# Two-layer mixture of experts behind a long convolution: gather indices read from the routing table, first-layer destinations computed at once, per-pair column copies dropped

## The chip, the cores and the metric

The kernel runs on one core of one Trainium2 chip. The time is that of the whole program on the device, in microseconds (us), the median of several executions. The core has five engines that run side by side and meet only at semaphores: PE (TensorE: matmuls and transposes), DVE (VectorE), ACT (ScalarE), POOL (GpSimd, which here also issues the indirect transfers) and SP (which issues the plain transfers).

## The reference, cut to what matters

```python
# x, v: (2, 11456, 128); N = 2*11456 = 22912 tokens, D = 128, E = 8 experts, F = 1024
u = x * v                                   # long convolution with a learned filter, by FFT
y = irfft(rfft(u, n=2*S) * rfft(h_filt, n=2*S))[:, :S]
x = (x * y).reshape(N, D)
# _moe_ref: first layer
logits = x @ w_gate;  expert_idx = argmax(logits);  gate_w = softmax(logits)[expert_idx]
out[mask] = gate_w * (relu(x[mask] @ w1[e]) @ w2[e])          # for each expert e, mask = its tokens
# _moe2_ref: second layer, on the first one's output, the same with one more factor
out[mask] = gate_w * sigmoid(x @ w_output_gate)[mask, e] * (relu(x[mask] @ w1[e]) @ w2[e])
```

Every token goes through exactly one of eight experts in each layer, so the rows have to be sorted by expert, run through two matrix products, and put back.

## The kernel before, in words

The program is a row of blocks with a barrier of all engines between them.

1. A filter stage and the convolution (64 channel pairs) leave the product `big` in SBUF, 180 columns of 128 tokens.
2. `gating` runs over 18 chunks of 10 columns. For each it computes the first layer's logits, picks the expert (`top1`), marks it in `member`, scales the tokens by their gate and writes them to DRAM as rows of `token_rows`. A row has W = 129 numbers: 128 of the token, and behind them the token's destination, the number of its row in the final output. Empty rows carry NOWHERE (2 to the 20th) there.
3. `route` (tag "a", and later "b" for the second layer) counts tokens per expert, gives each token a slot, and inverts that map by matmuls into PSUM bank 4: slot to source row. The result is copied to the integer table `pick` (L937), 128 partitions by 196 columns. A pair of tiles is 256 slots, so two columns of `pick`; there are 97 pairs, each with one expert (`expert_at`).
4. `mixture` (tag "a" or "b") runs over the 97 pairs. Its work is written out by hand for each engine in a function `body(i)`, and `skewed` runs it as three plain bodies, a hardware loop of two bodies per turn, and some plain bodies at the end. r is i mod 2 and names the buffer.

In `mixture`, with the engine's own order in each body:

- DVE: `indices(i+2)` copies two columns of `pick` to a small tile `idx` (L1179); `stage_w2(i)` copies the expert's second weights (L1184); `keep_hidden` four times, the low part of the relu (L1197); in between `keep_x(i+1)`, the low part of the turned tokens (L1189), and a copy of their destination column from the gathered rows into `dest` (L1191). In the odd bodies of layer a, `choose` follows: the second layer's gate and expert for four tiles, by `top1` (L596 to L619), L1210, and the rows for `slot_rows` (L1214, L1216).
- POOL: `gather(i+2)`, two indirect transfers of 128 rows (L1029), which wait for `idx` and for `x_kept`; then in layer a `split_w2(i)`, a subtraction over 128x1024 (L1004), which waits for DVE's L1184. In layer b `split_w2` runs on DVE and POOL has `scatter(i-2)` (L1039) in its place.
- PE: `layer1(i)` (24 matmuls, waits for `x_kept`), `turn(i+1)` (L1066), `turn_rows(i-2)` (L1103 in a, L1106 in b; in a it waits for `choose`'s `rows_ready`), `layer2(i-1)` (24 matmuls).
- ACT: the copy of the product (L1149), two copies of the first weights (L1130), four relus (L1156), the copy of the turned tokens (L1135), and in a the exponential of `choose` (L1163).

`x_kept` is what PE's next `layer1` waits for. It is given by the last instruction of `keep_x`, which before is the copy L1191, not the subtraction L1189. `stage_w2(i)` also waits until PE is through `layer2(i-2)`, that is, until PE stands at `layer1(i)`.

## Time and profile before

| | before |
|---|---|
| median of 3 runs | 2470.09 us (2468.71 to 2472.24) |
| span of the profiled execution | 2468.3 us |
| PE busy | 2256.1 us (91%) |
| DVE busy | 2061.0 us (83%) |
| POOL busy | 1627.7 us (66%) |
| ACT busy | 1229.4 us (50%) |
| mean granted TensorE clock | 0.951 of full |

The profiled execution's own time is its span, 2468.3 us; the median of the runs is 1.8 us above it. By the trace, the filter and the convolution take the first 778 us or so, gating runs to about 885 us, the first route to 985 us, mixture a to 1731 us, the second route to 1845 us and mixture b to the end. The page's shares are means over all of these. In mixture a an engine can be busy without working: an instruction that waits for something inside the engine counts as busy, and this shows only in its duration beside that of its like.

### The profile page before, as it was taken

To read this page: it belongs to the slowest core of one execution; us is meant where nothing else is said; L and a number is where in the kernel's file an instruction comes from. 1 tells how busy PE (TensorE), PEld (TensorE's weight loads), DVE (VectorE), ACT (ScalarE), POOL (GpSimd) and SP (SyncE) were. 2 spreads that over 40 slices of the span, in tenths; PEclk is the share of its full clock that TensorE was granted. 3 is DMA by queue.
4 is the path that set the end of the run, shared out by engine and by line. 5 is a ranking of instruction groups with operands and counts; after the bars stand their busy time and mean duration, and the time that the engine had idled before them with its cause. 6 is when DMAs were issued, how large, how long until landed. Compare 5 with 4: busy or idle time off the path is not lost. (4 is left out here: it accounts for less than half of the span.)

```text
span 2468.3 us, 57352 instructions
## 1 busy us (share of the span) xinstructions
PE 2256.1 (91%) x15678; PEld 2080.7 (84%) x15678; DVE 2061.0 (83%) x4493; ACT 1229.4 (50%) x2380; POOL 1627.7 (66%) x1678
## 2 busy tenths in 40 slices
PE   7999999999998939888888888889399999999998
PEld 5888888888887938888888888888379999999998
DVE  3888888888885789799999999999887777777775
ACT  2111111111111239666666666665487777777775
POOL 1999999999993140655555555555306777777776
PEclk8999999999997559999999999999699999999999
DMA  3111111111111250111111111112401111111111
GB/s 101 49 48 54 48 51 51 48 54 48 50 42 53 107 179 1 31 35 34 34 34 34 34 34 38 35 35 32 145 3 36 40 42 42 43 41 43 41 42 28
DMA packets 95438, 119.52 MB, mean 48 GB/s; under 512 B 14640, under 2 KB 81203, under 8 KB 95284
## 3 DMA queue, kind: packets, MB, share of 16 engines
q1 hardware_dynamic: 76788, 81.81, 11.0%
q0 software_dynamic: 18624, 37.40, 7.0%
q8 instruction: 12, 0.20, 0.0%
q14 instruction: 14, 0.11, 0.0%
HBM read 82.51 MB, written 37.55 MB: 49 GB/s over the span
## 5 line engine op out<-in xcount | busy, mean ns | idle before, releaser
L1029 POOL DMA_INDIRECT xg_a<-token_rows,idx_a x194 | 185.2, 955 | 386.9 <-DVE idx_a L1179 352.9
L322 ACT ACTIVATE uparts<-us 128x540 fp32r<-128x540 f32 x64 | 41.9, 654 | 589.9 <-PE bank L351 492.6
L1039 POOL DMA_INDIRECT out<-orow,idx x194 | 257.8, 1329 | 98.6 <-DVE idx L1240 51.1
L1029 POOL DMA_INDIRECT xg_b<-slot_rows,idx_b x194 | 191.1, 985 | 149.0 <-DVE idx_b L1179 90.8
L1071 PE MATMUL bank<-xt_a,w1s_a 128*128 128x256 f32 x776 | 225.3, 290 | 56.7 <-DVE dest L1191 56.6
L1197 DVE SCALAR_TENSOR_TENSOR ht_a<-bank,ht_a 128x512 fp32r<-128x512 f32 x388 | 248.1, 679 | 4.5 <-ACT ht_a L1156 4.4
L1197 DVE SCALAR_TENSOR_TENSOR ht_b<-bank,ht_b 128x512 fp32r<-128x512 f32 x388 | 248.3, 681 | 0.7 <-ACT ht_b L1156 0.6
L414 DVE TENSOR_TENSOR tmp<-bank,consts 90x512 f32<-90x512 f32 (+1 forms) x320 | 197.3, 616 | 52.6 <-POOL yb L498 39.5
L1004 POOL TENSOR_TENSOR w2s_a<-w_whole,w2s_a 128x1024 fp32r<-128x1024 f32 x97 | 232.9, 2401 | 7.6 <-DVE w2s_a L1184 5.6
L1071 PE MATMUL bank<-ht_a,w2s_a 128*128 128x256 f32 x776 | 228.2, 294 | 0.0
L1071 PE MATMUL bank<-ht_b,w2s_b 128*128 128x256 f32 x776 | 227.2, 293 | 0.0
L497 POOL TENSOR_TENSOR side<-tmp 90x256 f32<-90x256 f32 (+1 forms) x320 | 213.1, 666 | 18.0 <-DVE tmp L416 13.7
L1071 PE MATMUL bank<-xt_b,w1s_b 128*128 128x256 f32 x776 | 220.9, 285 | 2.5 <-DVE dest L1191 2.5
L1073 PE MATMUL bank<-xt_b,w1s_b 128*128 128x256 f32 x776 | 220.8, 284 | 0.0
L1073 PE MATMUL bank<-xt_a,w1s_a 128*128 128x256 f32 x776 | 220.7, 284 | 0.0
L1072 PE MATMUL bank<-xt_b,w1s_b 128*128 128x256 f32 x776 | 220.7, 284 | 0.0
L1072 PE MATMUL bank<-xt_a,w1s_a 128*128 128x256 f32 x776 | 220.4, 284 | 0.0
L1072 PE MATMUL bank<-ht_a,w2s_a 128*128 128x256 f32 x776 | 219.3, 283 | 0.0
L1073 PE MATMUL bank<-ht_a,w2s_a 128*128 128x256 f32 x776 | 219.2, 282 | 0.0
L1073 PE MATMUL bank<-ht_b,w2s_b 128*128 128x256 f32 x776 | 219.2, 282 | 0.0
L1072 PE MATMUL bank<-ht_b,w2s_b 128*128 128x256 f32 x776 | 218.9, 282 | 0.0
L1156 ACT ACTIVATE ht_b<-bank 128x512 fp32r<-128x512 f32 x388 | 210.4, 599 | 8.4 <-PE bank L1073 3.4
(195 smaller groups left out, 7654.9 us busy)
## 6 DMA issues: line engine op xcount, KB each, us to landing
slot_rows<-srow SPq DMA_DIRECT2D x49, 258.0 KB
token_rows<-arow SPq DMA_DIRECT2D x18, 645.0 KB, 2.9
us<-xc SPq DMA_DIRECT2D x64, 180.0 KB, 2.4
vs<-vc SPq DMA_DIRECT2D x64, 180.0 KB, 2.3
xe<-xc SPq DMA_DIRECT2D x64, 180.0 KB, 2.3
raw_a<-w1a SPq DMA_DIRECT2D x8, 512.0 KB, 6.7
w_whole<-w2a SPq DMA_DIRECT2D x8, 512.0 KB, 7.5
raw_b<-w1b SPq DMA_DIRECT2D x8, 512.0 KB, 6.4
```

The lines of the kernel that those rows point to most:

```text
L322: nc.scalar.activation(uparts[:, r, 0].rearrange("p s n -> p (s n)"), us[:, r].rearrange("p s n -> p (s n)"), ACT.Copy).then_inc(u_hi, 1)
L414: nc.vector.tensor_tensor(a.rearrange("p (a n) -> p a n", n=n), v, cos.unsqueeze(1).broadcast_to(shape), ALU.mult)
L497: nc.gpsimd.tensor_tensor(dst[0], a[:, 0:h], b[:, h:2 * h], re_op)
L1004: ops.tensor_tensor(w2s[:, r, 1, :], w2_whole[:, bass.ds(at, FF)], w2s[:, r, 0, :].bitcast(F32), ALU.subtract).then_inc(w2_staged, 1)
L1029: nc.gpsimd.indirect_dma_start(xg[:, 2 * r + c, :], None, source, bass.IndirectOffsetOnAxis(ap=idx[:, 2 * r + c:2 * r + c + 1].bitcast(U32 ...
L1039: nc.gpsimd.indirect_dma_start(target, bass.IndirectOffsetOnAxis(ap=idx2[:, 2 * r + c:2 * r + c + 1].bitcast(U32), axis=0), orow[:, 2 * r ...
L1071: pe.matmul(o, w[0], x[0], start=start, stop=False)
L1072: pe.matmul(o, w[0], x[1], start=False, stop=False)
L1073: return pe.matmul(o, w[1], x[0], start=False, stop=stop)
L1156: nc.scalar.activation(ht[:, r, 0, 512 * b:512 * b + 512], bank[:, b, :], ACT.Relu).then_inc(hid_hi, 1)
L1197: nc.vector.scalar_tensor_tensor(ht[:, r, 1, cols], bank[:, b, :], 0.0, ht[:, r, 0, cols].bitcast(F32), ALU.max, ALU.subtract).then_inc(hi ...
```

## The change

Three things are changed.

- POOL's gathers take their row numbers from `pick` itself, so `indices`, the tile `idx` and its semaphore are gone in both layers. The column of `pick` then has to be a constant of the instruction, so POOL's bodies in `mixture` are written out one by one (100 of them in each layer) in place of the hardware loop. The other engines keep their loops.
- `dest` of the first layer is computed in `route` from the same PSUM bank, by four instructions over all 196 columns. `keep_x` in layer a has no copy any more, and `x_kept` comes from its subtraction. Layer b keeps the copy.
- `token_rows` and the tiles `arow` and `xg_a` lose the 129th column (rows of 512 bytes and not 516), and gating loses the copy L735.

```diff
--- before.py
+++ after.py
@@ -128,7 +128,7 @@
         def sem(name):
             return ctx.enter_context(nc.semaphore(name))
 
-        token_rows = nc.dram_tensor("token_rows", (1 + B * N, W), F32, kind="Internal").ap()
+        token_rows = nc.dram_tensor("token_rows", (1 + B * N, D), F32, kind="Internal").ap()
         slot_rows = nc.dram_tensor("slot_rows", (1 + Q * P, W), F32, kind="Internal").ap()
 
         bank = ctx.enter_context(nc.psum_tensor("bank", [P, 8, 512], F32))
@@ -649,13 +649,13 @@
 
         return (NG * r + g) % 2
 
-    ac, arow = sb("ac", [P, 2, CH, D], stack=stack), sb("arow", [P, 2, CH, W], stack=stack)
+    ac, arow = sb("ac", [P, 2, CH, D], stack=stack), sb("arow", [P, 2, CH, D], stack=stack)
     at = sb("at", [P, 2, 4 * P], stack=stack)
     t = top1_tables(sb, "c", stack, CH, E)
     with nc.Block() as block:
         @block.sync
         def _(sp):
-            sp.dma_start(token_rows[0:1, :], const("padding")).then_inc(padding_out, 16)
+            sp.dma_start(token_rows[0:1, :], const("padding")[:, 0:D]).then_inc(padding_out, 16)
             rows = token_rows[1:, :].rearrange("(b p n) d -> p b n d", b=B, n=N2)
             per = N2 // CH
             for c in range(NCH):
@@ -730,10 +730,9 @@
                     const("dest")[:, bass.ds(c * CH, CH)].unsqueeze(2).broadcast_to([P, CH, E]), NOWHERE,
                     t["one"], ALU.is_lt, ALU.mult)
                 wait(dve, rows_out[r], 16 * half)
-                nc.vector.tensor_tensor(arow[:, r, 0:SPLIT, 0:D], tokens(c * CH, SPLIT),
-                                        g[:, 0:SPLIT].unsqueeze(2).broadcast_to([P, SPLIT, D]), ALU.mult)
-                nc.vector.tensor_copy(arow[:, r, :, D:W],
-                                      const("dest")[:, bass.ds(c * CH, CH)].unsqueeze(2)).then_inc(rows_ready, 1)
+                nc.vector.tensor_tensor(arow[:, r, 0:SPLIT, :], tokens(c * CH, SPLIT),
+                                        g[:, 0:SPLIT].unsqueeze(2).broadcast_to([P, SPLIT, D]),
+                                        ALU.mult).then_inc(rows_ready, 1)
 
             def stage(c, r):
 
@@ -762,7 +761,7 @@
                 pool.wait_ge(gate_ready, c + 1)
                 wait(pool, rows_out[r], 16 * half)
                 pool.sem_inc(issued, 1)
-                nc.gpsimd.tensor_tensor(arow[:, r, SPLIT:CH, 0:D], tokens(c * CH + SPLIT, CH - SPLIT),
+                nc.gpsimd.tensor_tensor(arow[:, r, SPLIT:CH, :], tokens(c * CH + SPLIT, CH - SPLIT),
                                         t["g"][:, SPLIT:CH].unsqueeze(2).broadcast_to([P, CH - SPLIT, D]),
                                         ALU.mult).then_inc(rest_ready, 1)
 
@@ -934,7 +933,14 @@
             link(V.tensor_reduce(ex_f[:, :], cmp[:, :, :], AX, ALU.add))
             V.tensor_scalar(expert_at[:, :], ex_f[:, :], float(E - 1), float(FF), ALU.min, ALU.mult)
             dve.wait_ge(used, NSTEP)
-            V.tensor_copy(pick[:, :], bank[:, 4, 0:Q])
+            at = bank[:, 4, 0:Q]
+            V.tensor_copy(pick[:, :], at)
+            if tag == "a":
+                far, late = cols["slot_f"], cols["row_f"]
+                V.tensor_scalar(far[:, :], at, 0.5, NOWHERE + 1.0, ALU.is_lt, ALU.mult)
+                link(V.tensor_scalar(late[:, :], at, N + 0.5, float(S - N), ALU.is_gt, ALU.mult))
+                link(V.scalar_tensor_tensor(far[:, :], at, -1.0, far[:, :], ALU.add, ALU.add))
+                V.tensor_tensor(dest[:, :], far[:, :], late[:, :], ALU.add)
 
 
 def mixture(nc, sem, sb, stack, tag, bank, weights, const, gate_s, member, pick, dest, expert_at, source,
@@ -946,20 +952,20 @@
 
     first = tag == "a"
     w1_parts, w2_whole = weights
-    names = ("idx", "turned", "x_hi", "x_kept", "w1_staged", "w2_hi", "w2_staged", "hid_done", "hid_hi", "hid_lo",
+    names = ("turned", "x_hi", "x_kept", "w1_staged", "w2_hi", "w2_staged", "hid_done", "hid_hi", "hid_lo",
              "y_done", "y_kept", "rows_turned", "shifted", "exped", "chain", "rows", "idx2", "issued",
              "padding")
-    (idx_ready, turned, x_hi, x_kept, w1_staged, w2_hi, w2_staged, hid_done, hid_hi, hid_lo, y_done, y_kept,
+    (turned, x_hi, x_kept, w1_staged, w2_hi, w2_staged, hid_done, hid_hi, hid_lo, y_done, y_kept,
      rows_turned, shifted, exped, chain, rows_ready, idx2_ready, issued, padding_out) = (
         sem(f"m_{n}_{tag}") for n in names)
     rows_in = [sem(f"rows_in{r}_{tag}") for r in range(2)]
-    xg = sb(f"xg_{tag}", [P, 4, W], stack=stack)
+    wide = D if first else W
+    xg = sb(f"xg_{tag}", [P, 4, wide], stack=stack)
     xt = sb(f"xt_{tag}", [P, 2, 2, 256], F32R, stack=stack)
     w1s = sb(f"w1s_{tag}", [P, 2, 2, FF], F32R, stack=stack)
     w2s = sb(f"w2s_{tag}", [P, 2, 2, FF], F32R, stack=stack)
     ht = sb(f"ht_{tag}", [P, 2, 2, FC * 256], F32R, stack=stack)
     yt = sb(f"yt_{tag}", [P, 2, 256], stack=stack)
-    idx = sb(f"idx_{tag}", [P, 4], I32, stack=stack)
     if first:
         rows_out = sem("rows_out_a")
         srow = sb("srow", [P, 4, W], stack=stack)
@@ -1022,13 +1028,12 @@
         @block.gpsimd
         def _(pool):
             def gather(g, half, r):
-                pool.wait_ge(idx_ready, g + 1)
                 wait(pool, x_kept, g - 1)
                 pool.sem_inc(issued, 1)
                 for c in range(2):
                     nc.gpsimd.indirect_dma_start(
                         xg[:, 2 * r + c, :], None, source,
-                        bass.IndirectOffsetOnAxis(ap=idx[:, 2 * r + c:2 * r + c + 1].bitcast(U32), axis=0),
+                        bass.IndirectOffsetOnAxis(ap=pick[:, 2 * g + c:2 * g + c + 1].bitcast(U32), axis=0),
                     ).then_inc(rows_in[r], 16)
 
             def scatter(g, r):
@@ -1052,7 +1057,8 @@
                 if not first and on(i, 2):
                     scatter(i - 2, r)
 
-            skewed(pool, body)
+            for i in range(STEPS):
+                body(i, i // 2, i % 2)
             if not first:
                 for r in range(2):
                     pool.wait_ge(rows_out[r], 32 * ((pairs + 1 - r) // 2))
@@ -1174,10 +1180,6 @@
         def _(dve):
             ch = Chain(dve, chain, TOP1_LINKS_EXTRA)
 
-            def indices(g, half, r):
-                wait(dve, rows_in[r], 32 * half)
-                nc.vector.tensor_copy(idx[:, 2 * r:2 * r + 2], pick[:, bass.ds(2 * g, 2)]).then_inc(idx_ready, 1)
-
             def stage_w2(g, r):
                 at = expert(dve, g)
                 wait(dve, y_done, g - 1)
@@ -1186,10 +1188,12 @@
 
             def keep_x(g, r):
                 dve.wait_ge(x_hi, g + 1)
-                nc.vector.tensor_tensor(xt[:, r, 1, :], bank[:, 4, 0:256], xt[:, r, 0, :].bitcast(F32),
-                                        ALU.subtract)
-                nc.vector.tensor_copy(dest[:, bass.ds(2 * g, 2)].unsqueeze(2),
-                                      xg[:, 2 * r:2 * r + 2, D:W]).then_inc(x_kept, 1)
+                ins = nc.vector.tensor_tensor(xt[:, r, 1, :], bank[:, 4, 0:256], xt[:, r, 0, :].bitcast(F32),
+                                              ALU.subtract)
+                if not first:
+                    ins = nc.vector.tensor_copy(dest[:, bass.ds(2 * g, 2)].unsqueeze(2),
+                                                xg[:, 2 * r:2 * r + 2, D:W])
+                ins.then_inc(x_kept, 1)
 
             def keep_hidden(g, r, b):
                 dve.wait_ge(hid_hi, 4 * g + b + 1)
@@ -1215,15 +1219,9 @@
                                         gate.unsqueeze(2).broadcast_to([P, 4, D]), ALU.mult)
                 nc.vector.tensor_copy(srow[:, :, D:W], to.unsqueeze(2)).then_inc(rows_ready, 1)
 
-            if first and pairs < T2:
-                nc.vector.memset(dest[:, 2 * pairs:2 * T2], NOWHERE)
-            indices(0, 0, 0)
-            indices(1, 0, 1)
             keep_x(0, 0)
 
             def body(i, half, r):
-                if on(i, -2):
-                    indices(i + 2, half + 1, r)
                 if on(i, 0):
                     stage_w2(i, r)
                     if not first:
```

The order of DVE's instructions in the odd body of mixture a, from the body's start to `choose`, in the kernel before (`w2s_a` is the staged second weights, `ht_a` the hidden tile, `xt_a` the turned tokens):

```order
L1179 COPY idx_a<-pick 128x2
L995 ISA
L995 TENSOR_LOAD expert_at
L995 ISA x2
L119 REGISTER_ALU
L1184 ISA
L1184 TENSOR_SCALAR w2s_a<-w_whole 128x1024
```

and of the changed one:

```order
L1001 TENSOR_LOAD expert_at
L1001 ISA x2
L119 REGISTER_ALU
L1186 ISA
L1186 TENSOR_SCALAR w2s_a<-w_whole 128x1024
```

The copy ahead of the staging is gone; the staging is now DVE's first instruction of the body. Further on in the same body, before:

```order
L1189 TENSOR_TENSOR xt_a<-bank,xt_a 128x256
L1191 ISA
L1191 COPY dest<-xg_a 128x2
L1195 REGISTER_ALU
L1197 SCALAR_TENSOR_TENSOR ht_a<-bank,ht_a 128x512
L596 TENSOR_SCALAR sh_a<-bank 128x4x8
```

and now:

```order
L1190 REGISTER_ALU
L1191 TENSOR_TENSOR xt_a<-bank,xt_a 128x256
L1199 REGISTER_ALU
L1201 SCALAR_TENSOR_TENSOR ht_a<-bank,ht_a 128x512
L596 TENSOR_SCALAR sh_a<-bank 128x4x8
```

The subtraction is followed at once by the hidden tile's last part, and the signal that PE waits for comes one instruction earlier.

POOL in mixture a, one body of the loop before, with the semaphores that each instruction waits for:

```order
L119 REGISTER_ALU [waits m_idx_a]
L1029 DMA xg_a<-token_rows,idx_a 128x129 [waits m_x_kept_a]
L1029 DMA xg_a<-token_rows,idx_a 128x129
L995 ISA
L995 TENSOR_LOAD expert_at
L995 ISA x2
L119 REGISTER_ALU [waits m_w2_hi_a]
L1004 ISA [waits m_y_done_a]
L1004 TENSOR_TENSOR w2s_a<-w_whole,w2s_a 128x1024
```

and one body of the written-out row now:

```order
L1034 DMA xg_a<-token_rows,pick 128x128 [waits m_x_kept_a]
L1034 DMA xg_a<-token_rows,pick 128x128
L1001 TENSOR_LOAD expert_at
L1001 ISA x2
L1010 ISA [waits m_w2_hi_a,m_y_done_a]
L1010 TENSOR_TENSOR w2s_a<-w_whole,w2s_a 128x1024
```

The gathers no longer wait for DVE's copy, only for the buffer; what follows them on POOL is unchanged, and the order holds 815 rows for POOL where it held 205.

## Rows read from the trace of the kernel before

**Rows 1.** Windows: busy time by engine, steady stretches of mixture a and b.

```profile
core 0: us, PE busy (x) PEld busy (x) DVE busy (x) ACT busy (x) POOL busy (x), PEclk, DMA share, GB/s
1019.00:1705.00 686.00, 604.79 (x4862) 585.03 (x4861) 646.95 (x1531) 422.52 (x765) 387.82 (x270) 1.00 0.16 35
1845.00:2462.00 617.00, 604.08 (x5044) 602.67 (x5044) 476.48 (x971) 476.00 (x873) 448.93 (x388) 0.99 0.16 40
```

**Rows 2.** Waits in mixture a: waiter, awaited, us in total, times, longest.

```profile
PE bank L1071 <- DVE dest L1191: 56.6, 46, 1.5
PE bank L1103 <- DVE srow L1216: 26.9, 47, 0.7
```

**Rows 3.** Timeline of DVE, one odd and one even body: start, duration, instruction.

```profile
1300.67 1.84 DVE L1179 COPY idx_a<-pick 128x2 int32 x1
1302.42 0.68 DVE L1184 TENSOR_SCALAR w2s_a<-w_whole 128x1024 fp32r x1
...
1305.15 2.88 DVE L1191 COPY dest<-xg_a 128x2 f32 x1
...
1308.55 0.17 DVE L596 TENSOR_SCALAR sh_a<-bank 128x32 f32<-128x32 f32 x1
...
1312.04 0.16 DVE L1179 COPY idx_a<-pick 128x2 int32 x1
1312.49 0.69 DVE L1184 TENSOR_SCALAR w2s_a<-w_whole 128x1024 fp32r x1 [0.30 <-issue]
...
1323.79 0.17 DVE L596 TENSOR_SCALAR sh_a<-bank 128x32 f32<-128x32 f32 x1
```

**Rows 4.** Timeline of POOL, same stretch.

```profile
1300.06 2.42 POOL L1004 TENSOR_TENSOR w2s_a<-w_whole,w2s_a 128x1024 fp32r<-128x1024 f32 x1
...
1305.62 2.38 POOL L1004 TENSOR_TENSOR w2s_a<-w_whole,w2s_a 128x1024 fp32r<-128x1024 f32 x1
...
1314.33 0.95 POOL L1029 DMA_INDIRECT xg_a<-token_rows,idx_a  x1 [0.30 <-issue]
1315.30 2.42 POOL L1004 TENSOR_TENSOR w2s_a<-w_whole,w2s_a 128x1024 fp32r<-128x1024 f32 x1
```

**Rows 5.** Timeline of PE and ACT, same odd body and the start of the next.

```profile
1300.41 0.28 PE L1071 MATMUL bank<-xt_a,w1s_a 128*128 128x256 f32 x1
...
1303.98 0.38 ACT L1135 ACTIVATE xt_a<-bank 128x256 fp32r<-128x256 f32 x1
...
1306.75 0.28 PE L1073 MATMUL bank<-ht_a,w2s_a 128*128 128x256 f32 x1
...
1308.26 0.38 PE L1071 MATMUL bank<-xt_a,w1s_a 128*128 128x256 f32 x1 [1.23 <-DVE dest L1191]
```

**Rows 6.** Timeline of DVE, last bodies of mixture a, where no indices are left to copy.

```profile
1705.03 0.17 DVE L596 TENSOR_SCALAR sh_a<-bank 128x32 f32<-128x32 f32 x1
...
1712.42 2.33 DVE L1184 TENSOR_SCALAR w2s_a<-w_whole 128x1024 fp32r x1
...
1717.98 0.17 DVE L596 TENSOR_SCALAR sh_a<-bank 128x32 f32<-128x32 f32 x1
```

**Rows 7.** Timeline of PE in mixture b, one body to the next.

```profile
2103.47 0.38 PE L1066 MATMUL bank<-consts,xg_b 128*128 128x128 f32 x2
...
2109.67 0.38 PE L1066 MATMUL bank<-consts,xg_b 128*128 128x128 f32 x2
```

**Rows 8.** Timeline of POOL in mixture b, scatters of two bodies.

```profile
2102.02 1.82 POOL L1039 DMA_INDIRECT out<-orow,idx  x1 [0.30 <-issue]
...
2107.32 1.36 POOL L1039 DMA_INDIRECT out<-orow,idx  x1 [0.92 <-DVE idx L1240]
```

**Rows 9.** Timeline from the first route into mixture a.

```profile
984.22 0.36 DVE L937 CAST pick<-bank 128x196 int32<-128x196 f32 x1 [0.58 <-PE bank L843]
...
986.01 1.13 POOL L1029 DMA_INDIRECT xg_a<-token_rows,idx_a  x1 [73.97 <-DVE idx_a L1179]
```

**Rows 10.** The copy L735 of gating: count, ns least/median/most.

```profile
L735 DVE COPY arow<-consts x18: 161/165/1016, 779.1 to 880.9; 128x10 f32 x14, 128x10 f32<-128x10 f32 x4
```

## The prediction

> **What bounds the kernel now.** I read the table of busy time by windows first, then the waits, then the timelines of one pair of bodies. In the steady stretch of mixture a (1019 to 1705 us) DVE is busy 646.95 of 686 us and PE 604.79; in mixture b PE is busy 604.08 of 617 and DVE only 476.48 [rows 1]. So b is bound by PE, and a by something that keeps both short of full. The waits name it: in a, PE waits 46 times for DVE's column copy L1191 (56.6 us, 1.23 each) and 47 times for `srow`, the end of `choose` (26.9 us, 0.57 each) [rows 2]. Both are DVE being late, once each in a pair of bodies.
>
> The timeline shows why DVE is late. A pair of bodies, from one `choose` to the next, takes 1323.79 - 1308.55 = 15.24 us [rows 3]. In it the copy of two indices per partition takes 1.84 us in the odd body and 0.16 in the even one, and the copy of two destinations 2.88 us [rows 3]. These long ones end with POOL's subtraction L1004: 1300.67 + 1.84 = 1302.51 beside 1300.06 + 2.42 = 1302.48, and 1305.15 + 2.88 = 1308.03 beside 1305.62 + 2.38 = 1308.00 [rows 3, 4]. A small copy on DVE is held until POOL's subtraction is over; at 0.16 it has met none. The second is the one that hurts: `x_kept` hangs on it, and PE starts its next `layer1` only at 1308.26 after a wait of 1.23 [rows 5].
>
> The Trainium skill (SBUF — State Buffer, "Who interferes with whom") says that DVE and GpSimd share one pair of ports, that a DVE copy or tensor_scalar from SBUF to SBUF in a two-port mode takes the pair for the whole instruction, and that whoever comes second is blocked until the other is done. By that rule the two ends that coincide are the trace agreeing. It also speaks against this change, since DVE's staging L1184 is a tensor_scalar of that kind and would be held where the copy ahead of it was held; this is the first rival below.
>
> **The change part by part, mixture a.** What goes from DVE in a pair: the odd index copy, 1302.42 - 1300.67 = 1.75 us from start to start; the odd destination copy, 2.88 less the 0.08 or so by which neighbours overlap (the index copy's 1.84 took 1.75 of the line), 2.80; and an index and a destination copy of 0.16 in the even body, which by the same overlap are worth about 0.07 each [rows 3]. Sum 4.69, which leaves DVE 15.24 - 4.69 = 10.55 us of work in a pair.
>
> PE's own need is more than that, so it becomes the bound. An odd body runs without a wait from 1300.41 to the last matmul's start at 1306.75, and one spacing of about 0.12 later (6.34 us over the body's 48 matmuls and the transposes between) the next body could begin: 6.46 us, or 12.92 a pair [rows 5]. The end of mixture a gives the same from another side. There the indices have run out, L1179 is not issued, and from `choose` to `choose` it takes 1717.98 - 1705.03 = 12.95 us, although L1184 was held there (2.33 us in place of 0.69) [rows 3, 6]. A lower bound is b's body, 2109.67 - 2103.47 = 6.20, or 12.40 a pair [rows 7]; b has a smaller transpose in the place of L1103, so a will not quite reach it. The upper bound is today's 15.24. I take 12.92.
>
> Is everything else in time at that pace? Count from PE's start P of an odd `layer1`, P = 1300.41. DVE's L1184 waits for PE to stand there, so it starts at P. ACT has the turned tokens at 1304.36, P + 3.95 [rows 5]; DVE's subtraction takes some 0.4 more, so `x_kept` is given at about P + 4.35, two microseconds before PE needs it at P + 6.46. Then the last part of the hidden tile (0.6; 1308.03 to 1308.55 in the row), and `choose` from about P + 4.95 for 1312.04 - 1308.55 = 3.49 us, to P + 8.45 [rows 3]. PE needs it after the even body's 24 matmuls (2.9) and the transposes of the tokens (0.2), at P + 9.56, so the 0.57 waits go too, with 1.1 us to spare. The even L1184 starts 0.45 later, as today (1312.04 to 1312.49), at P + 8.9, and ends at P + 9.5.
>
> POOL's subtraction moves. Today gather and subtraction of the even body come in this order behind the index copy: the gather is held until 1312.04, so the subtraction starts at 1315.30, 2.1 us behind the end of L1184, and lies over the next odd body's first copy [rows 3, 4]. Afterwards the gathers need only `x_kept` (P + 4.3) and are through at about P + 6.9 (two times 0.95 + 0.30 [rows 4]), the even subtraction starts at P + 9.5 and ends at P + 11.9, a microsecond before DVE's next L1184 at P + 12.92. The following gathers run from there to P + 14.5, and the odd subtraction to P + 16.9, which is 4.0 us into the next odd body and again before its `choose` at 4.95. So no DVE instruction of the copying kind should lie beside it. Gathers themselves are stretched when DVE is in large SBUF work: in b the scatter takes 1.82 us at one place and 1.36 at another [rows 8]. Here that could cost one gather 0.7 us, and 4.0 becomes 4.7: still before 4.95, but this is the thinnest margin.
>
> 686 us at 15.24 are 45 pairs, so the term is 45 x (15.24 - 12.92) = 104.4 us less. Its bounds are 45 x 2.84 = 128 and 0. The first bodies before 1019 us and the last pair may give a microsecond or two; I count none.
>
> **The other parts.** Gating loses 18 copies L735. The median is 0.165 us, the most 1.016 [rows 10], beside POOL's multiplication. By the same overlap they are worth 0.07 each if DVE's chain sets the pace there, 1.3 us; between 0 (hidden behind PE and ACT) and 18 x 0.165 = 3. I take 1. The route of a gains four instructions over 128x196 behind the cast of `pick`, which takes 0.36 [rows 9]: 4 x 0.36 = 1.4 us, on the path, since the barrier waits for DVE. Against it the first gather no longer waits for index copies, some 0.3 of the 1.79 from 984.22 to 986.01 [rows 9]. Together +1.1, between 0 and 2. In b the same 0.3 at the start is gained.
>
> Mixture b is bound by PE today and stays so; the index copies there cost DVE 0.07 each in its idle time. POOL is close to its limit there, though: its only idle stretch above the usual 0.30 is 0.92 in a pair [rows 8], so 0.62 of 12.40 us is free. Its instructions are the same, with fewer register instructions between. That the code is written out once and not looped should cost nothing, but no long straight run of POOL is in this trace; bounds: nothing (or a little less, as register instructions go) and, as the first gather of all took 1.13 in place of 0.95 [rows 4, 9], 0.18 on each of 4 transfers a body, 0.72, less the free 0.31, so +0.41 x 97 = 40 us. I take 0, the nearer row being the plain repeated transfers.
>
> Rows of 512 in place of 516 bytes I cost at nothing: the DMA engines are busy 0.16 of that stretch [rows 1], and a gather issued at P + 4.3 is for the body after next, some ten microseconds later. If they mattered it would be to the good.
>
> Sum, against the profiled execution: 2468.3 - 104.4 - 1 + 1.1 - 0.3 = 2363.7. The median of the runs stood 1.8 above the span, so 2365.
>
> **The rivals.**
>
> *The held time moves to L1184.* For it: at 1712.42 it did just that, 1.64 us more than its 0.69 [rows 6]. Against it: that one still met a subtraction started late by an index copy, and even so the pair took 12.95. With one held L1184 DVE needs 10.55 + 1.64 = 12.2, hidden; with both held 13.8, so the gain is 45 x 1.4 = 63 us, 2407. The same if the odd subtraction slides beyond P + 4.95 and holds parts of `choose`. Chance 15%, from 2375 to 2435.
>
> *Nothing changes hands*: all 4.4 us of holding (1.68 + 2.72) reappear on other DVE instructions, and only the issue of four small copies goes, 45 x 0.29 = 13 us, 2457. The end of a speaks against it [rows 6]. 4%.
>
> *Slower than before: written-out POOL code.* If straight code costs POOL x us more on each of its transfers, b becomes POOL-bound: per body 4x - 0.31. That exceeds the gain from 4x - 0.31 > 103 / 97, x > 0.34 us, twice the 0.18 of the one slow first gather. At x = 0.4, b costs 97 x 1.29 = 125 and the time is 2490. 4%.
>
> *Better*: a reaches b's pace, 12.40: 2365 - 45 x 0.52 = 2342. 6%.
>
> **How the numbers follow.** Forecast with its own range of 2353 to 2378: 71%. Held L1184: 15%. Better: 6%. All reappears: 4%. Slower: 4%. The range for eight in ten takes the forecast, most of the better case and the first half of the held case: 2345 to 2405. What can be told from no change is about 0.2%, 5 us. Faster 0.95 (a little of the fourth and fifth case is within 5 us), same 0.01, slower 0.04.
>
> **What would show it.** In the changed profile: PE's waits for DVE in mixture a gone or under 5 us; `choose` to `choose` 12.9; DVE busy in the steady stretch about 0.82 of it, PE 0.98; L1184's successor at 0.69 in nearly all of its 97; POOL's subtraction starting right behind it in the even bodies; mixture b still 6.2 a body and no PE wait for gathers. Wrong would be: a long staging instruction or long small ones inside `choose`, a pair at 13.5 or more, or PE waiting for `xg_b` in b.

## The result, and the profile after

The changed kernel takes 2363.68 us (median of 4 runs, 2361.86 to 2363.98) where the one before took 2471.16 in the same comparison. The ratio is 0.956, with a 95% interval of 0.9547 to 0.9574: 107 us less. The span of its profiled execution is 2361.7 us, 106.6 less than before. The forecast was 2365, with a range of 2345 to 2405.

Two stretches of the windows of the changed kernel, the steady ones of mixture a and of mixture b; the columns are those of [rows 1]:

```profile
core 0: us, PE busy (x) PEld busy (x) DVE busy (x) ACT busy (x) POOL busy (x), PEclk, DMA share, GB/s
...
1019.00:1600.00 581.00, 581.00 (x4859) 581.00 (x4859) 451.11 (x1348) 426.67 (x765) 401.96 (x271) 1.00 0.15 41
1740.00:2355.00 615.00, 604.05 (x5044) 602.64 (x5044) 471.76 (x873) 475.88 (x873) 447.59 (x388) 0.99 0.16 40
```

In this stretch of mixture a the trace has PE busy for all of 581 us, where it was busy for 604.79 of 686; DVE's busy share fell from 0.94 to 0.78 [rows 1]. Mixture b is as it was. PE's waits in all of mixture a:

```profile
PE bank L1072 <- DMA xg_a<-token_rows,pick: 6.8, 1, 6.8
PE bank L1077 <- DVE xt_a L1191: 2.7, 2, 1.7
PE bank L1109 <- DVE srow L1220: 0.7, 1, 0.7
PE bank L1109 <- ACT yt_a L1155: 0.5, 1, 0.5
```

The 46 and 47 waits of [rows 2], 83.5 us, are gone but for the fill at the start and the end of the mixture. One pair of bodies on DVE (L1186 is the staging, L1191 the subtraction after which `x_kept` is given, L596 and L601 in `choose`):

```profile
1301.05 0.18 DVE L596 TENSOR_SCALAR sh_a<-bank 128x32 f32<-128x32 f32 x1
...
1304.49 0.16 DVE L1220 COPY srow<-dest 128x4 f32 x1
1304.81 0.69 DVE L1186 TENSOR_SCALAR w2s_a<-w_whole 128x1024 fp32r x1 [0.16 <-issue]
...
1309.35 0.70 DVE L1186 TENSOR_SCALAR w2s_a<-w_whole 128x1024 fp32r x1 [1.12 <-PE bank L1079]
1311.10 1.89 DVE L1201 SCALAR_TENSOR_TENSOR ht_a<-bank,ht_a 128x512 fp32r<-128x512 f32 x3 [1.05 <-ACT ht_a L1162]
1313.03 0.42 DVE L1191 TENSOR_TENSOR xt_a<-bank,xt_a 128x256 fp32r<-128x256 f32 x1
...
1313.97 0.18 DVE L596 TENSOR_SCALAR sh_a<-bank 128x32 f32<-128x32 f32 x1
```

From `choose` to `choose` it takes 1313.97 - 1301.05 = 12.92 us, where it took 15.24 [rows 3]. DVE now waits for PE (1.12) and for ACT (1.05) in each pair; before, it waited for nobody but was held. POOL in the same stretch:

```profile
1305.79 2.41 POOL L1010 TENSOR_TENSOR w2s_a<-w_whole,w2s_a 128x1024 fp32r<-128x1024 f32 x1 [2.26 <-DVE w2s_a L1186]
1308.34 0.95 POOL L1034 DMA_INDIRECT xg_a<-token_rows,pick  x1
1309.60 1.26 POOL L1034 DMA_INDIRECT xg_a<-token_rows,pick  x1 [0.30 <-issue]
1310.89 2.40 POOL L1010 TENSOR_TENSOR w2s_a<-w_whole,w2s_a 128x1024 fp32r<-128x1024 f32 x1
```

The first subtraction starts 0.29 us behind the end of the even staging (1305.50) and ends at 1308.20, 1.15 us before the next staging. The second ends at 1313.29, 0.68 before `choose`. Neither lies over a DVE instruction that it could hold: all 97 stagings of the layer took between 0.685 and 0.762 us. From here on the staging is DVE's copy of the second weights, and an instruction is held when it takes longer than its like while POOL is at work.

### The profile page after: what moved, and what is told of

The parts are those of the page before. It is cut to its first block and busy times, and to the rows that moved or that the text cites. A ratio compares the mean times of both kernels' runs of the same rounds, so it can differ in the third digit from the quotient of the medians.

```text
span 2361.7 us, 55985 instructions
## 1 busy us (share of the span) xinstructions
PE 2230.4 (94%) x15678; PEld 2075.8 (88%) x15678; DVE 1851.1 (78%) x4187; ACT 1233.8 (52%) x2380; POOL 1638.6 (69%) x1677
## 5 line engine op out<-in xcount | busy, mean ns | idle before, releaser
L1034 POOL DMA_INDIRECT xg_a<-token_rows,pick x194 | 200.1, 1031 | 161.9 <-issue 109.5
L1034 POOL DMA_INDIRECT xg_b<-slot_rows,pick x194 | 190.4, 981 | 147.2 <-SPq L1013 80.9
L497 POOL TENSOR_TENSOR side<-tmp 90x256 f32<-90x256 f32 (+1 forms) x320 | 212.3, 664 | 18.0 <-DVE tmp L416 13.5
```

Of the source, the lines that this page charges most:

```text
L497: nc.gpsimd.tensor_tensor(dst[0], a[:, 0:h], b[:, h:2 * h], re_op)
L1034: nc.gpsimd.indirect_dma_start(xg[:, 2 * r + c, :], None, source, bass.IndirectOffsetOnAxis(ap=pick[:, 2 * g + c:2 * g + c + 1].bitcast(U3 ...
```

## The experiments

Pairs are the time from one `choose` or one staging to the same in the next pair, in the steady part of mixture a. Each ratio is against the kernel before as it ran in the same comparison. L601 is the first instruction of `choose` that reads two operands from SBUF; alone it takes 0.19 us, a small copy 0.16 and the staging 0.69.

| kernel | median us | ratio, 95% interval | pair us | held on DVE, with its whole duration in us |
|---|---|---|---|---|
| before | 2471 | 1 | 15.24 | index copy 1.84, destination copy 2.88 |
| destinations only | 2411.71 | 0.9764 (0.9749 to 0.9779) | 13.97 | index copy 1.91, L601 1.71 |
| pick only | 2376.65 | 0.9623 (0.9608 to 0.9637) | 13.29 | destination copies 0.97 and 1.27 |
| written out only | 2466.65 | 0.9981 (0.9971 to 0.999) | 15.19 | index copy 1.85, destination copy 2.83 |
| copies as reductions | 2389.60 | 0.9675 (0.966 to 0.9689) | 13.49 | staging 2.32, L601 1.22 |
| changed, again | 2363.37 | 0.9566 (0.9553 to 0.9579) | 12.92 | none |
| changed, wide rows | 2364.49 | 0.9571 (0.9558 to 0.9584) | 12.92 | none |
| pick and reduction | 2362.71 | 0.9563 (0.955 to 0.9576) | 12.92 | none |
| destinations late | 2362.84 | 0.9563 (0.9549 to 0.9576) | 12.9 | none |
| changed, gathers late | 2464.99 | 0.9976 (0.9967 to 0.9986) | 15.15 | staging 1.5 or 3.0, L601 1.7 to 2.2 |
| changed, even gathers late | 2421.81 | 0.9802 (0.9786 to 0.9819) | 14.19 | staging 3.03, L601 1.28 |
| changed, odd gathers late | 2363.70 | 0.9567 (0.9551 to 0.9583) | 12.91 | L601 0.96 |

### One half: destinations only

```diff
 # route, tag "a": the four instructions that compute dest, as in the change
 # keep_x, layer a
-                nc.vector.tensor_copy(dest[:, bass.ds(2 * g, 2)].unsqueeze(2), xg[:, 2 * r:2 * r + 2, D:W])
```

> The kernel before with the destinations of layer a computed in its route and the per-pair destination copy dropped in a; index copies, POOL's loop and 129-column rows stay. My theory (small DVE copies are held by POOL's subtraction, and PE is the bound once DVE needs under 12.92 us a pair): DVE needs 15.24 - 2.87 = 12.37, under 12.92, so one half of the change gives nearly all of the gain: about 2366 to 2372, pair 12.9 to 13.1, odd index copy still 1.8 us. Rival (each copy is worth its own length, gains add): 45 x 2.87 is cut at PE's 2.32 only by chance, and the other half must then be worth little; or, with half of the gain here, 2415.

The time was 2411.71, a gain of 59 us and not of about 100. My number missed. The rival's second one, 2415, is near, but the trace gives another reason for it. DVE of this kernel (L1186 is here the index copy, L1191 the staging):

```profile
1302.78 1.91 DVE L1186 COPY idx_a<-pick 128x2 int32 x1
...
1308.56 1.71 DVE L601 TENSOR_TENSOR eq_a<-eq_a,consts 128x32 f32<-128x32 f32 x1
```

and POOL:

```profile
1302.24 2.41 POOL L1011 TENSOR_TENSOR w2s_a<-w_whole,w2s_a 128x1024 fp32r<-128x1024 f32 x1
...
1307.80 2.41 POOL L1011 TENSOR_TENSOR w2s_a<-w_whole,w2s_a 128x1024 fp32r<-128x1024 f32 x1
```

L601 takes 1.71 us where it took 0.19, and ends at 1310.27, POOL's subtraction at 1310.21. With the destination copy gone, `choose` comes forward, and its first instruction with two operands in SBUF comes under the same subtraction. The Trainium skill (SBUF — State Buffer, "Who interferes with whom") says that a DVE instruction with two SBUF inputs contends with a GpSimd instruction that reads SBUF. The trace agrees: L596 to L600 read PSUM, two of them with one small operand in SBUF beside it, and went through beside the subtraction at 0.18 to 0.19; L601 did not. The pair adds up: 10.55 us of DVE's own work, 1.83 and 0.07 for the index copies, 1.52 of holding on L601, in all 13.97, as measured.

### The other half: pick only

```diff
 # mixture: no indices(), no idx; POOL's bodies written out
-                        bass.IndirectOffsetOnAxis(ap=idx[:, 2 * r + c:2 * r + c + 1].bitcast(U32), axis=0),
+                        bass.IndirectOffsetOnAxis(ap=pick[:, 2 * g + c:2 * g + c + 1].bitcast(U32), axis=0),
```

> The kernel before with gathers reading the routing table and POOL's bodies written out; the destination copy per pair stays in a. My theory: the even subtraction of POOL moves 2 us forward, the odd one ends at about P + 4.1, so the destination copy in the odd body (at about P + 4.35) is held hardly at all, at most 0.5 us: nearly all of the gain again, 2364 to 2372, destination copy under 0.7 us, pair 12.9 to 13.0. Rival (gains add): the copy keeps its 2.88 us, DVE needs 15.24 - 1.82 = 13.4 a pair, and PE still waits for it: 2385 to 2390.

2376.65: most of the gain (94 us), but some 5 us above what I gave, and well under the rival's 2385. Its DVE:

```profile
1304.45 0.97 DVE L1191 COPY dest<-xg_a 128x2 f32 x1
...
1311.80 1.27 DVE L1191 COPY dest<-xg_a 128x2 f32 x1
```

and its POOL and PE:

```profile
1302.97 2.41 POOL L1004 TENSOR_TENSOR w2s_a<-w_whole,w2s_a 128x1024 fp32r<-128x1024 f32 x1
...
1310.64 2.41 POOL L1004 TENSOR_TENSOR w2s_a<-w_whole,w2s_a 128x1024 fp32r<-128x1024 f32 x1 [2.22 <-DVE w2s_a L1184]
...
1312.93 0.28 PE L1073 MATMUL bank<-ht_a,w2s_a 128*128 128x256 f32 x1
1313.31 0.38 PE L1071 MATMUL bank<-xt_a,w1s_a 128*128 128x256 f32 x1
```

The odd destination copy is held for less (0.97, not 2.88), as the subtraction now comes earlier; but the even one, which was free before, is under the even subtraction now (1310.64 + 2.41 = 1313.05; the copy ends at 1313.07). I had looked at the odd one alone. DVE is not full here: 10.55 us, 0.14 for the two copies themselves and 0.81 and 1.11 of holding make 12.6 of 13.29. The even copy costs because `x_kept` hangs on it: PE starts its next `layer1` at 1313.31, 0.38 us behind the matmul before it, where neighbours are 0.12 apart; that is most of the 0.37 above 12.92. The two halves gain 59 and 94 us and together 107: they do not add, because what one leaves of the holding the other also removes, and PE caps the rest.

### The form of the copies

The kernel before with all its copies, waits and signals in place; only the form is another.

```diff
-                nc.vector.tensor_copy(idx[:, 2 * r:2 * r + 2], pick[:, bass.ds(2 * g, 2)]).then_inc(idx_ready, 1)
+                nc.vector.tensor_reduce(idx[:, 2 * r:2 * r + 2], pick[:, bass.ds(2 * g, 2)].unsqueeze(2), AX,
+                                        ALU.max).then_inc(idx_ready, 1)
-                nc.vector.tensor_copy(dest[:, bass.ds(2 * g, 2)].unsqueeze(2),
-                                      xg[:, 2 * r:2 * r + 2, D:W]).then_inc(x_kept, 1)
+                nc.vector.tensor_reduce(dest[:, bass.ds(2 * g, 2)], xg[:, 2 * r:2 * r + 2, D:W], AX,
+                                        ALU.max).then_inc(x_kept, 1)
```

> The kernel before with the index and destination copies of both layers kept in place, with the same waits and signals, but issued as reductions over an axis of length one. My theory (the hold comes from the form of the copy, which wants what POOL's subtraction has): no hold, each at 0.1 to 0.2 us, L1184 may be held once in a pair (about 2.3 us); DVE needs 10.9 to 12.5 a pair, PE is the bound: 2365 to 2385. Rival (it is the handing over of indices and destinations, or their order among the waits, that costs): unchanged, 2470.

2389.6: 81 us of the 107 with not one instruction fewer. It lies 5 us above the range I gave. DVE (L1185 is the staging):

```profile
1306.90 0.15 DVE L1179 TENSOR_REDUCE idx_a<-pick 128x2 int32 x1
1306.97 2.32 DVE L1185 TENSOR_SCALAR w2s_a<-w_whole 128x1024 fp32r x1
...
1312.63 1.22 DVE L601 TENSOR_TENSOR eq_a<-eq_a,consts 128x32 f32<-128x32 f32 x1
```

and POOL:

```profile
1306.31 2.42 POOL L1004 TENSOR_TENSOR w2s_a<-w_whole,w2s_a 128x1024 fp32r<-128x1024 f32 x1
...
1311.39 2.40 POOL L1004 TENSOR_TENSOR w2s_a<-w_whole,w2s_a 128x1024 fp32r<-128x1024 f32 x1
```

The reduction of two numbers starts inside POOL's subtraction and takes 0.15 us; the copy of the same two numbers took 1.84 in that place [rows 3]. Right behind it the staging is held: POOL ends at 1308.73, and the staging's own work follows, to 1309.29. Later in the pair the same happens to L601. So the hold hangs on the instruction's form and on what POOL does meanwhile, not on the handing over, and here it passed to the next instruction of a contending form. The rival is excluded.

### Pick only, with the destination copy as a reduction

```diff
 # on top of pick only
-                nc.vector.tensor_copy(dest[:, bass.ds(2 * g, 2)].unsqueeze(2),
-                                      xg[:, 2 * r:2 * r + 2, D:W]).then_inc(x_kept, 1)
+                nc.vector.tensor_reduce(dest[:, bass.ds(2 * g, 2)], xg[:, 2 * r:2 * r + 2, D:W], AX,
+                                        ALU.max).then_inc(x_kept, 1)
```

> The kernel before with gathers reading the routing table and POOL's bodies written out, and the destination copy per pair kept in both layers but issued as a reduction over an axis of length one; 129-column rows stay. My theory (what was left over in the pick-only kernel, 13.29 against 12.92 a pair, is the copy being held, 0.97 and 1.27 us, and nothing else): pair 12.92, the reduction at 0.15, and without the four instructions in the route the time is the changed kernel's within 2 us, 2361 to 2366. Rival (the column has to leave the loop to free PE): about 2376, as pick-only.

2362.71, beside 2363.37 of the changed kernel in the same comparison, and a pair of 12.92. The destination column may stay in the loop; it only had to be moved without being held. Computing all destinations at once, as the change does, is one of two ways to that end that cannot be told apart in time.

### POOL late again, without any copy

Three kernels bring POOL's lateness back without any copy: the gather waits for DVE's staging in every body, in the even or in the odd ones. This is somewhat more than the index copies did. Behind them the even subtraction started 2.12 us after the end of its staging (1315.30, staging to 1313.18 [rows 3, 4]); in the first two of these kernels it starts some 3.05 us after it, and in the changed one 0.29.

```diff
                 if on(i, -2):
+                    if first:                      # and r == 0: even bodies; and r == 1: odd bodies
+                        pool.wait_ge(w2_hi, i + 1)
                     gather(i + 2, half + 1, r)
```

> The changed kernel with POOL's gather of body i+2 in layer a also waiting for DVE's staging of body i, so that POOL's subtraction comes about 2.5 us later in each body, as it did behind the index copies. No DVE copy is there to be held. My theory (the hold goes to whichever DVE instruction of the contending kind lies beside the subtraction, and costs only where DVE then needs over 12.92 us a pair): the even subtraction runs from P + 12.0 to P + 14.4 and holds the odd staging (2.2 us in place of 0.7); the odd one runs from P + 3.3 or later to P + 5.7 or later and holds one of choose's two-input instructions (L601) by 0 to 1.2 us. DVE needs 10.6 + 1.5 + 0.6, about at PE's 12.92: pair 12.9 to 13.5, time 2365 to 2391. Rival (holds come only with the tiny copies): pair 12.92 and no long instruction anywhere, 2364.

2464.99: the gain is gone, with no small copy anywhere on DVE before `choose`. Even my upper end (2391) was far too low. The rival (no long instruction) is wrong too. DVE (L1188 is the staging):

```profile
1313.58 3.05 DVE L1188 TENSOR_SCALAR w2s_a<-w_whole 128x1024 fp32r x1 [0.26 <-PE bank L1081]
...
1319.91 2.24 DVE L601 TENSOR_TENSOR eq_a<-eq_a,consts 128x32 f32<-128x32 f32 x1
```

The staging is held for 2.36 us where I had 1.5, and L601 for 2.05 where I had 0.6. With DVE's own 10.55 that makes 14.96, near the pair of 15.15. I had treated the holds as fixed prices, and the one depends on the other: the held staging gives its signal late, so the gather behind it and POOL's next subtraction start later, and that one holds more of L601. In the odd gathers late, below, the same wait stands behind a staging that is not held; there the subtraction starts 0.88 us ahead of `choose` and L601 is held for 0.77, here it starts 0.41 us behind the start of `choose` (1319.68) and L601 is held for 2.05. That a longer hold on L601 in turn lengthens the one on the staging is not shown.

Many pairs here are 15.6 and 14.7 us in turn. Two neighbours by windows (the columns of [rows 1]), and PE in the second:

```profile
1304.62:1319.27 14.65, 14.25 (x120) 14.02 (x119) 13.73 (x31) 9.48 (x17) 8.13 (x6) 1.00 0.12 35
1319.27:1334.86 15.59, 13.62 (x102) 13.39 (x101) 12.90 (x32) 9.37 (x17) 9.05 (x8) 0.89 0.12 35
...
1324.97 0.81 PE L1111 MATMUL bank<-ident_gates,yt_a 128*128 128x144 f32 x4 [1.97 <-DVE srow L1222]
```

The granted clock of PE is 0.89 in the long pair and 1.00 in the short one: after PE's wait of 1.97 us for `srow` a part of the long pair ran at the lower level, 1.2 GHz. The next staging then waits 1.76 us for PE, comes under less of the subtraction and takes 1.52. In all, the clock adds nothing to be seen: the two kinds of pair average 15.15, and the pairs with no such stretch in them or just before take 15.14 to 15.17, two near 1420 us (15.09 and 15.47) left aside.

> As late-gathers, but only the gathers of even bodies wait for the staging (the ones that wait, before, for the index copy behind choose). My theory as it stands after late-gathers (POOL works in order, so a late even gather pushes the even subtraction over the odd staging and the odd subtraction over choose's L601; both are held, and a held DVE makes the next even gather later still): L1186 held by about 1.6 us and L601 by about 1.0 in each pair, pair 13.3 to 14.0, 2383 to 2415, like the copies issued as reductions (13.49). Rival (two holds together still fit under PE's 12.92, and it was the odd wait that cost in late-gathers): 2364 to 2370.

2421.81, a pair of 14.19, 7 us above the range of times and 0.2 above that of pairs. DVE and POOL (the first row is the even staging):

```profile
1305.05 0.69 DVE L1188 TENSOR_SCALAR w2s_a<-w_whole 128x1024 fp32r x1
...
1308.74 3.03 DVE L1188 TENSOR_SCALAR w2s_a<-w_whole 128x1024 fp32r x1 [0.27 <-PE bank L1081]
...
1315.05 1.28 DVE L601 TENSOR_TENSOR eq_a<-eq_a,consts 128x32 f32<-128x32 f32 x1
```

```profile
1308.78 2.43 POOL L1010 TENSOR_TENSOR w2s_a<-w_whole,w2s_a 128x1024 fp32r<-128x1024 f32 x1
...
1313.87 2.41 POOL L1010 TENSOR_TENSOR w2s_a<-w_whole,w2s_a 128x1024 fp32r<-128x1024 f32 x1
```

The mechanism is the one stated: both instructions are held in each pair. L601 is held for 1.09 us, as expected; the staging for 2.34 and not 1.6, as it lies under the whole subtraction. The granted clock is 1.00 in the steady part. The rival (the two fit under PE's 12.92) is wrong.

> As late-gathers, but only the gathers of odd bodies wait for the staging. My theory: the even subtraction stays early (P + 9.5 to P + 12), so the odd staging is not held; the odd gathers start about a microsecond later and the odd subtraction ends near P + 5.7, so L601 (P + 5.6) is held by 0 to 0.3 us: pair 12.92 to 13.0, 2363 to 2369. Rival (any wait of POOL on DVE brings the old time back): above 2400.

2363.70, not to be told from the changed kernel, although L601 is held in the steady part (POOL's subtraction runs from 1300.43 to 1302.84):

```profile
1301.31 0.18 DVE L596 TENSOR_SCALAR sh_a<-bank 128x32 f32<-128x32 f32 x1
1301.94 0.96 DVE L601 TENSOR_TENSOR eq_a<-eq_a,consts 128x32 f32<-128x32 f32 x1
...
1314.22 0.18 DVE L596 TENSOR_SCALAR sh_a<-bank 128x32 f32<-128x32 f32 x1
```

I had given 0 to 0.3 us for that hold; it is 0.77 (0.96 less 0.19). It costs nothing, for DVE of the changed kernel has some 2.2 us of waits in a pair. The staging stays at 0.70. The rival (any wait of POOL on DVE brings the old time back) is wrong.

### The parts that I had costed small

The changed kernel ran once more as the yardstick for the small differences.

> The changed kernel once more, as the yardstick for the three beside it: 2363 to 2365.

It took 2363.37 us (2363.34 to 2364.71).

```diff
 # written out only: the kernel before, with
-            skewed(pool, body)
+            for i in range(STEPS):
+                body(i, i // 2, i % 2)
```

> The kernel before with POOL's bodies in both mixtures written out and nothing else. My theory (POOL is not the bound, its transfers are the same): same time within 0.2%, 2466 to 2474. Rival (straight code costs POOL 0.1 to 0.2 us a transfer, hidden in the changed kernel by what it gained elsewhere): 5 to 40 us slower, to be seen in a longer mixture b.

2466.65, ratio 0.9981: slightly faster, if anything, with the pair at 15.19 in place of 15.24. POOL's scatters in mixture b took 1.326 us each in the mean where they took 1.331, and its gathers 0.984 where they took 0.985. Straight code does not slow these transfers, so the slower rival of the prediction is excluded.

```diff
 # changed, wide rows: the changed kernel, with
-        token_rows = nc.dram_tensor("token_rows", (1 + B * N, D), F32, kind="Internal").ap()
+        token_rows = nc.dram_tensor("token_rows", (1 + B * N, W), F32, kind="Internal").ap()
 # arow and xg_a at W columns again, and gating's copy of the column back
```

> The changed kernel with 129-column rows in token_rows, arow and xg of layer a and gating's copy of the column, read by nobody. My theory (transfers are not waited for; the copy costs 0.07 us a chunk): 0 to 2 us slower than the changed kernel, all of it in gating, pair of bodies still 12.92. Rival (516-byte rows that straddle boundaries slow the gathers): more than 5 us slower.

2364.49 beside 2363.37, ranges that overlap, and the same pair. From gating's first L733 (the multiplication ahead of the copy L735) to the first instruction of the route it takes 886.43 - 779.2 = 107.2 us with the copy and 884.67 - 777.5 = 107.2 without. Row width and L735 are worth nothing measurable.

```diff
 # destinations late: the four instructions leave the route and stand in mixture a
+                V.tensor_scalar(far[:, :], pick[:, :], 0.5, NOWHERE + 1.0, ALU.is_lt, ALU.mult)
+                put(1, V.tensor_scalar(late[:, :], pick[:, :], N + 0.5, float(S - N), ALU.is_gt, ALU.mult))
+                put(2, V.scalar_tensor_tensor(far[:, :], pick[:, :], -1.0, far[:, :], ALU.add, ALU.add))
+                V.tensor_tensor(dest[:, :], far[:, :], late[:, :], ALU.add)
             keep_x(0, 0)
```

> The changed kernel with the four destination instructions moved from the end of layer a's route to the head of its mixture, where DVE waits about 6 us for the first gathered rows; they read the integer table in place of PSUM. My theory (they stand on the path in the route and are hidden in the mixture): first gather about 1.2 us earlier, time 1 us less, 2362 to 2363. Rival (the first gather starts on a fixed schedule behind the barrier, or the instructions are not on the path): no difference.

Its trace, from the cast to the first gather:

```profile
982.59 0.36 DVE L936 CAST pick<-bank 128x196 int32<-128x196 f32 x1 [0.57 <-PE bank L842]
...
983.28 0.26 DVE L1223 TENSOR_SCALAR far<-pick 128x196 f32<-128x196 int32 x1 [0.32 <-PEq L810]
984.05 1.13 POOL L1029 DMA_INDIRECT xg_a<-token_rows,pick  x1 [73.58 <-issue]
```

The cast is 1.46 us ahead of the gather. In the changed kernel it is 2.78:

```profile
983.84 0.36 DVE L937 CAST pick<-bank 128x196 int32<-128x196 f32 x1 [0.57 <-PE bank L842]
...
986.62 1.13 POOL L1034 DMA_INDIRECT xg_a<-token_rows,pick  x1 [74.51 <-issue]
```

So 1.3 us is won in the trace, as expected; in the medians (2362.84 and 2363.37) the difference is within the scatter.

## Why the prediction was right, point by point

The sum gave a span of 2363.7 and 2361.7 was measured. The large term and its mechanism held, and two small terms missed: gating's 1 us did not come, and the first bodies, counted at nothing, gave 2.7. That these partly cancel is luck.

- *PE becomes the bound at 12.92 a pair.* Measured 12.92. The mixture from first gather to the next route's first instruction went from 1737.8 - 986.0 = 751.8 us to 1632.0 - 986.6 = 645.4, 106.4 less. From the first `choose` to the last, 711.8 us became 607.8, 104.0 less, for a term of 104.4. From the first gather to the first `choose` 32.9 became 30.2: these first bodies I had named and not counted.
- *DVE needs 10.55 us a pair.* Its waits for PE and ACT (1.12 and 1.05) take 2.17 of 12.92, which leaves 10.75 with the small gaps of issue that the 10.55 also holds; two overlaps of 0.07 lost at the waits make 10.6 of it. The experiments add to about the same number with each hold on top: 13.97 in destinations only, and 10.6 + 0.3 for four small reductions + 1.63 + 1.03 = 13.6 against 13.49 in the copies as reductions.
- *A small copy is held until POOL's subtraction is over.* Borne out by the form of the copies. That whoever comes second is blocked, the reading beside it, is not borne out at the longest hold; see below the list.
- *POOL's subtractions move clear of DVE.* With P = 1309.05, PE's start of the odd body, the odd one ended at P + 4.24 where I had 4.0 to 4.7, and `choose` began at P + 4.92 where I had 4.95. The gathers behind `x_kept` start at P + 5.20 and not P + 4.3, 0.8 us behind the end of DVE's subtraction, which I had left out; nothing waits for them there. The stretching of one gather was 0.31 us (1.26 for 0.95), not 0.7. That margin was the thinnest, I wrote; the odd gathers late show that it was less thin than thought, since 0.77 us of holding there is free.
- *Gating, 1 us less.* This step failed, at the lower bound that I had given it: 885.42 - 778.2 = 107.2 before and 885.49 - 778.3 = 107.2 after. What the copies took on DVE turned into waiting: its waits for PE at L597, in `top1`, rose from 5.9 us to 8.0 over the stage.
- *The route, 1.1 more.* From the cast to the first gather 1.79 us became 2.78, 0.99 more.
- *Mixture b, the same, and 0.3 at its start.* From its first gather to the end 621.75 and 621.7 us. From the cast of `pick` to its first gather 1.70 us became 1.42 (1844.85 to 1846.55, and 1738.59 to 1740.01), the 0.3. PE waits for nothing new. The terms above leave 0.9 of the 106.6 us; it lies in the two routes, and what it is was not looked into.
- *The signs.* PE's waits for DVE in mixture a are 3.4 us (I had under 5), DVE is busy for 0.78 of the steady stretch (0.82: my 10.55 had gaps in it that do not count as busy), PE for all of it (0.98).
- *The rivals.* Written-out code as the slower case is excluded. The held staging was the right rival: in the copies as reductions and in the late even gathers it does what was described, at 13.5 and 14.2 a pair where I had 13.8 for both held. What I had wrong was its upper end, 2435: I priced the holds as fixed amounts, and in the late gathers they grow until the whole gain is gone (2465). The likeliest case did not depend on it.

What failed outright was my expectation of the halves, written after the result. "DVE below 12.92, so PE is the bound" took DVE's work with the other holds as they were, while each hold removed moves the instructions behind it, which may come under the same subtraction.

One reading of the prediction leaves an open end. The long destination copy of the kernel before starts at 1305.15, ahead of the subtraction that it ends with (1305.62 [rows 3, 4]), and within POOL's second gather. Its like in the body before also starts within a gather:

```profile
1299.40 0.16 DVE L1191 COPY dest<-xg_a 128x2 f32 x1
...
1299.10 0.94 POOL L1029 DMA_INDIRECT xg_a<-token_rows,idx_a  x1 [0.30 <-issue]
...
1304.65 0.95 POOL L1029 DMA_INDIRECT xg_a<-token_rows,idx_a  x1 [0.30 <-issue]
```

46 such copies of mixture a took 0.15 to 0.17 us, so a gather alone does not hold them. In the late gathers the staging of 3.05 us, too, starts 0.07 ahead of the subtraction (1313.58 and 1313.65). Why the long hold on the copy begins 0.47 us ahead of the subtraction's recorded start stays open; the recorded spans on POOL are rough. The prediction's sum uses durations only and does not hang on who came first.

Not tried: taking L601's second operand out of SBUF, which would show its hold by itself.

## What to carry to other kernels

A tiny instruction with a long duration on DVE (2.88 us for two numbers a partition) was a hold by another engine here: look for the POOL instruction that ends with it. Before you remove it, write down where the other engine's long instruction will lie afterwards and which instruction of a contending form comes next to it; the gain is the whole hold only if nothing does. Here moving POOL earlier gave all of the gain together with either of two ways of not making the destination copy in a contending form (computed at once, or as a reduction), and PE's own 12.92 us a pair is the cap on it. No semaphore stands for such a hold: the engines of this kernel meet at more than their semaphores, other than said at the start.

## What was not expected of the hardware

- A copy and a reduction over an axis of length one move the same two numbers, alone in the same 0.15 to 0.16 us. Beside a POOL subtraction of 2.4 us the copy takes 1.84 and the reduction 0.15.
- Where DVE and POOL also signal each other, a hold did not keep its size: starting POOL's even subtraction 3.04 us behind its staging and not 0.29 took the pair from 12.92 us to 14.19, and the same wait in both bodies took it to 15.15, with the same instructions on all engines.
- A hold can begin before the instruction that holds, by the recorded times: 0.47 us before it at the long destination copy, beside a gather that by itself held none of 46 copies.
